# The first triangular inverse: blocks of 16 joined by products on TensorE, and k and q by features from two DMA queues

**Profiler page.** The page is one execution under the profiler, slowest core; times in us unless marked ns, Lnnn a source line. Parts: engine busy times, 40 slices in busy tenths (PEclk is TensorE's granted clock), DMA queues, the critical chain, the costliest instruction groups (busy, mean ns, idle before and its releaser), DMA issues.

```text
span 1009.2 us, 23146 instructions
## 1 busy us (share of the span) xinstructions
PE 986.9 (98%) x9823; PEld 828.3 (82%) x9823; DVE 557.7 (55%) x883; ACT 374.1 (37%) x698; POOL 111.3 (11%) x109
## 2 busy tenths in 40 slices
PE   5899999999999999999999999999999999999998
PEld 4468878897888898888888788889788888888898
DVE  7869764565765444676344495445477443322433
ACT  3345345552324342324343322434132433312433
POOL 4125554450000010000001000001000000000000
PEclk9999999999999999999999999999999999999999
DMA  9248889788965566875557786457666456766662
GB/s 219 77 147 284 287 277 286 246 289 261 268 188 158 168 204 202 233 228 173 160 161 234 210 249 182 153 160 219 192 185 188 142 158 196 225 191 193 192 191 80
DMA packets 88117, 203.34 MB, mean 201 GB/s; under 512 B 11568, under 2 KB 31152, under 8 KB 87536
## 3 DMA queue, kind: packets, MB, share of 16 engines
q1 hardware_dynamic: 87584, 201.56, 65.9%
q10 hardware_dynamic: 432, 0.30, 0.1%
HBM read 166.04 MB, written 31.46 MB: 196 GB/s over the span
## 4 chain that ended last, share of the span: by engine, by line
PE 95%; DVE 3%; issue 1%; DMA 1%; ACT 0%; SPq 0%; POOL 0%; DVEq 0%; POOLq 0%
PE bank L477 29%; PE bank L478 28%; PE bank L479 28%; PE bank L535 2%; PE bank L639 1%; PE bank L560 1%; PE bank L585 1%; PE bank L604 1%; PE bank L591 1%; PE bank L588 1%; PE bank L633 1%; PE bank L636 1%; DMA kq<-in_kq_dram 1%; PE bank L516 0%; PE bank L505 0%
## 5 line engine op out<-in xcount | busy, mean ns | idle before, releaser
L882 ACT CAST g_hi<-g_sb 128x512 fp32r<-128x512 f32 x168 | 104.2, 620 | 243.0 <-DVE g_sb L1161 152.8
L477 PE MATMUL bank<-x_hi,w_two 128*128 128x512 f32 x432 | 169.8, 393 | 0.0
L478 PE MATMUL bank<-x_lo,w_two 128*128 128x512 f32 x432 | 168.5, 390 | 0.0
L479 PE MATMUL bank<-x_hi,w_two 128*128 128x512 f32 x432 | 168.2, 389 | 0.0
L1166 DVE SCALAR_TENSOR_TENSOR g_sb<-f_sb,neg_alpha,e_sb 128x512 f32<-128x512 f32 x96 | 75.7, 789 | 165.4 <-ACT f_sb L877 165.3
L1172 DVE TENSOR_TENSOR g_lo<-g_sb,g_hi 128x512 fp32r<-128x512 f32 x168 | 121.2, 721 | 68.2 <-ACT g_hi L882 67.9
L477 PE MATMUL bank<-w_two,g_hi 128*128 128x384 f32 x384 | 130.8, 341 | 0.0
L479 PE MATMUL bank<-w_two,g_lo 128*128 128x384 f32 x384 | 128.8, 335 | 0.0
L478 PE MATMUL bank<-w_two,g_hi 128*128 128x384 f32 x384 | 128.6, 335 | 0.0
L1161 DVE TENSOR_TENSOR g_sb<-e_sb,bank 128x512 f32<-128x512 f32 x72 | 49.4, 686 | 137.3 <-PE bank L479 137.0
L477 PE MATMUL bank<-m_hi,w_two 128*128 128x512 f32 x288 | 115.8, 402 | 0.0
(11 more groups left out here) (126 smaller groups left out, 1360.2 us busy)
## 6 DMA issues: line engine op xcount, KB each, us to landing
w_two<-split_scratch SPq DMA_DIRECT2D x340, 384.0 KB, 3.5
split_scratch<-w_two SPq DMA_DIRECT2D x68, 384.0 KB, 4.5
v_raw<-in_v_dram SPq DMA_DIRECT2D x12, 384.0 KB, 4.3
out_dram<-o_sb SPq DMA_DIRECT2D x23, 192.0 KB, 3.7
kq<-in_kq_dram SPq DMA_DIRECT2D x10, 384.0 KB, 5.8
k_raw<-in_kr_dram SPq DMA_DIRECT2D x5, 768.0 KB, 6.7
w_ring<-in_win_dram SPq DMA_DIRECT2D x16, 192.0 KB, 4.3
w_ring<-in_wout_dram SPq DMA_DIRECT2D x16, 192.0 KB, 4.4
```

The source lines that it names most:

```text
L477: pe.matmul(dst, lhs_hi, rhs_hi, start=start, stop=False)
L478: pe.matmul(dst, lhs_hi, rhs_lo, start=False, stop=False)
L479: return pe.matmul(dst, lhs_lo, rhs_hi, start=False, stop=stop)
L882: act.copy(g_hi[:, j % GR], g_sb[:, j % GR]).then_inc(gh_ok, 1)
```

**Timings so far.**

| what | value |
|---|---|
| busy share of the span | PE 98%, DVE 55%, ACT 37%, POOL 11% |
| PE busy tenths, the first three of 40 slices of 25.2 us | 5, 8, 9 |
| PE busy in 68 to 90 us, and in 90 to 200 us | 22.00 of 22, and 109.19 of 110 |
| DMA busy share in 0:8, 8:15, 15:23, 23:32, 32:42.3 us | 0.78, 1.08, 1.02, 0.83, 0.00 |
| first product of the first feed-forward unit | at 67.72 us |
| ScalarE's four copies after a group of products of chunk 3 | from 31.58 to 33.26 us |
| gaps after the chain's products, filled by three filler products | 43.81 to 45.13, 46.02 to 47.26 us |

**Computes.**

```python
def _attn_ref(q, k, v, beta):
    k_n = k / (np.linalg.norm(k, axis=-1, keepdims=True) + 1e-06)
    ...
    for t in range(S):
        kt, vt, bt = (k_n[:, :, t], v[:, :, t], beta[:, :, t, None])
        y[:, :, t] = np.einsum('bhd,bhde->bhe', q[:, :, t], state)
        v_old = np.einsum('bhde,bhd->bhe', state, kt)
        state = state + bt[:, :, :, None] * np.einsum('bhd,bhe->bhde', kt, vt - v_old)

def _moe_ref(x, w_a, w_b, w_out):
    return (x @ w_a * (x @ w_b) @ w_out)

def _moe2_ref(x, w_in, w_out, alpha):
    h = x @ w_in
    g = np.maximum(h, 0.0) + alpha * np.minimum(h, 0.0)
    return (g @ w_out)
```

**Modification.** The first pair's blocks of 16 are no longer joined to 32 on VectorE. After R16, VectorE transposes the upper half of the 16-wide inverse (UP) and both halves of the full one (XT); TensorE multiplies the corner block by it (J1); ScalarE copies the product; TensorE multiplies again (J2); VectorE subtracts the result in the transposed inverse. This is done for chunk 0 ahead of its chain and for chunk 1 within the chain of chunk 0. The corner block is prepared by ScalarE (CR) in buffers that GpSimd has cleared. The products GG(2, 1) and GG(3, 1) move from before the solver's last rows into the chains, with banks of their own. Loads of k and q by features for chunks 0 to 3 are split by feature halves between SyncE's and ScalarE's queues. Semaphore declarations and some waits are cut below.

```diff
...
         att, y0_bank, g0_bank = bank[6:8], bank[2:4], (bank[1], bank[4], bank[5], bank[3])
-        spare = bank[0], bank[2]
+        gg_bank = {(3, 0): (bank[0], bank[2]), (2, 1): (bank[1], bank[4]), (3, 1): (bank[4], bank[5])}
+        gg_turn = {(3, 0): 0, (2, 1): 1, (3, 1): 2}
+        j_bank = bank[0], bank[2]
...
         xt = sb("xt", [P, SB, SB])
+        low_rows = sb("low_rows", [P, 1])
+        corner = g_sb[:, 0:2].rearrange("p a (u i) -> p (a u) i", i=SB)
+        turned = g_sb[:, 2:4].rearrange("p a (u i) -> p (a u) i", i=SB)
+        upright = prod[:].rearrange("p b x -> p (b x)")[:, 0:SB * BB].rearrange("p (u c) -> p u c", c=BB)
         r_sb = sb("r_sb", [P, 2, UH, D])
...
         seq += [("LT", 1, 0), ("LT", 1, 1), ("LV", 0), ("LV", 1), ("LK", 1)] + [("WL", n) for n in range(RG)] + [("VS", 0), ("VS", 1)]
-        seq += [("F", 3)] * 9 + [("SQ", 0), ("KS", 0), ("SQ", 1), ("KS", 1), ("KN", 0), ("KI", 0)]
+        seq += [("F", 3)] * 13 + [("SQ", 0), ("KS", 0), ("SQ", 1), ("KS", 1), ("LTA", 0), ("KN", 0), ("LTA", 1), ("KI", 0)]
         seq += [("GK", 0), ("GE", 0, 0), ("GE", 0, 1), ("DG0", 0), ("GK", 1), ("GE", 1, 0), ("GE", 1, 1), ("DG0", 1), ("IN", 0)]
-        seq += [("GQ", 0), ("GQ", 1), ("GC",), ("LOW", 0, EB), ("GG", 2, 0), ("LOW", 0, BB), ("GG", 3, 0), ("GG", 2, 1), ("GG", 3, 1)]
-        for n in range(4, 15):
-            seq += [("F", 3, R16 + n)] * 2
-        for n in range(1, ROWS + 1):
-            seq += [("ROW", 0, n)]
-        seq += [("XT", 0)] + [("F", 3, ROWS)] * 3
+        seq += [("CR",), ("GQ", 0), ("GQ", 1), ("LOW", 0, EB), ("GC",), ("GG", 2, 0), ("GG", 3, 0)]
+        for n in range(1, R16 + 1):
+            seq += [("ROW", 0, n)] + [("F", 3, n)] * (2 * (n > R8))
+        seq += [("UP",), ("J1", 0), ("F", 3, R16), ("F", 3, R16), ("XT", 0), ("J2", 0), ("F", 3, R16), ("F", 3, R16)]
         seq += [("PT", 0, 0, 0), ("PT", 0, 1, 0)]
-        beside0 = {(0, "H2"): [("PT", 0, 1, 1), ("SQ", 2)], (0, "H3"): [("KS", 2)], (0, "HY"): [("XL", 0, 0, T)],
+        beside0 = {(0, "H2"): [("PT", 0, 1, 1), ("J1", 1), ("SQ", 2)], (0, "H3"): [("GG", 2, 1), ("KS", 2)],
+                   (0, "H4"): [("J2", 1)], (0, "HY"): [("XL", 0, 0, T)],
                    (1, "H1"): [("PT", 1, 0, 0), ("WS", 0)], (1, "H2"): [("PT", 1, 1, 0), ("WS", 1), ("SQ", 3)],
-                   (1, "H3"): [("PT", 1, 1, 1), ("WS", 2)], (1, "H4"): [("KS", 3), ("KN", 1), ("WS", 3), ("WT", 0), ("WT", 1)]}
+                   (1, "H3"): [("GG", 3, 1), ("PT", 1, 1, 1), ("WS", 2)], (1, "H4"): [("KS", 3), ("KN", 1), ("WS", 3), ("WT", 0), ("WT", 1)]}
         for c, kinds in enumerate((("H2", "H3", "H4", "HS", "HY"), ("H1", "H2", "H3", "H4", "HY", "HS"))):
             for kind in kinds:
-                seq += [(kind, c)] + [("F", 0, 1)] * (3 * (kind not in ("HS", "HY"))) + beside0.get((c, kind), [])
+                some = 0 if kind in ("HS", "HY") else 1 if (c, kind) in ((0, "H2"), (0, "H3"), (0, "H4"), (1, "H3")) else 3
+                seq += [(kind, c)] + beside0.get((c, kind), []) + [("F", 0 if c else 3, R16)] * some
...
-        def load_kq(queue, p, e):
-            queue.dma_start(kqz(p)[LOW[0], e, 0:4], kq[p, e, 0].rearrange("d s (w t) -> d s w t", t=T)).then_inc(kq_ld[p % 2], 16)
-            queue.dma_start(kqz(p)[LOW[1], e, 0:3], kq[p, e, 1, :, 0:3].rearrange("d s (w t) -> d s w t", t=T)).then_inc(kq_ld[p % 2], 16)
-            queue.dma_start(kqz(p)[LOW[1], e, 4], kq[p, e, 1, :, 3].rearrange("d (w t) -> d w t", t=T)).then_inc(kq_ld[p % 2], 16)
+        def load_kq(queue, p, e, h):
+            if h == 0:
+                queue.dma_start(kqz(p)[LOW[0], e, 0:4], kq[p, e, 0].rearrange("d s (w t) -> d s w t", t=T)).then_inc(kq_ld[p % 2], 16)
+            else:
+                queue.dma_start(kqz(p)[LOW[1], e, 0:3], kq[p, e, 1, :, 0:3].rearrange("d s (w t) -> d s w t", t=T)
+                                ).then_inc(kq_ld[p % 2], 16)
+                queue.dma_start(kqz(p)[LOW[1], e, 4], kq[p, e, 1, :, 3].rearrange("d (w t) -> d w t", t=T)).then_inc(kq_ld[p % 2], 16)
+        def load_kq0(queue, i, e, h):
+            two = slice(1, 4 + h, 2 + h) if i else slice(0, 3, 2)
+            queue.dma_start(kq0[LOW[h], e, two], kq[0, e, h, :, i:i + 3:2].rearrange("d s (w t) -> d s w t", t=T)
+                            ).then_inc((qt0_ld if i else kt0_ld)[e], 16)
...
                     pe.wait_ge(kq_ld[p % 2], 96 * ((p + 1) // 2))
-                    if c == 3:
-                        if g:
-                            pe.wait_ge(sp_free, 2)
-                        bk, filled = spare, (sp_full, sp_full)
+                    if (c, g) in gg_bank:
+                        if (c, g) == (2, 1):
+                            pe.wait_ge(pt0_ok, 3)
+                        elif (c, g) == (3, 1):
+                            pe.wait_ge(sp_free, 4)
+                            pe.wait_ge(pt0_ok, 4)
+                        bk, filled = gg_bank[c, g], (sp_full, sp_full)
                     else:
...
                         else:
-                            pe.wait_ge(sp_free, 4)
+                            pe.wait_ge(j1_ok, 2)
                         pe.wait_ge(solve, st[2] + 1)
                     pe.matmul(bank[st[1]][:, :], warm[:, 0:P], warm[:], start=True, stop=True)
+                elif kind == "J1":
+                    c = st[1]
+                    if c == 0:
+                        pe.wait_ge(sp_free, 2)
+                        pe.wait_ge(corner_ok, 1)
+                        pe.wait_ge(up_ok, 1)
+                    for n in range(c * U, c * U + U):
+                        for i in range(4):
+                            mm = pe.matmul(j_bank[0][quad(i), n * BB:n * BB + BB], corner[quad(i), n, :], upright[quad(i), n, :],
+                                           start=True, stop=True)
+                    mm.then_inc(j1_full, 1)
+                elif kind == "J2":
+                    c = st[1]
+                    pe.wait_ge(j1_ok, c + 1)
+                    if c == 0:
+                        pe.wait_ge(xh16_ok, 1)
+                    for n in range(c * U, c * U + U):
+                        for i in range(4):
+                            mm = pe.matmul(j_bank[1][quad(i), n * BB:n * BB + BB], turned[quad(i), n, :], xt[quad(i), n, BB:SB],
+                                           start=True, stop=True)
+                    mm.then_inc(j2_full, 1)
                 elif kind == "H1":
...
                         pe.wait_ge(solve, NSOL * p + NSOL)
+                        if c < 2:
+                            pe.wait_ge(join_ok, c + 1)
                     bk = in_banks(*st)
...
                         pe.wait_ge(gc_ok, 1)
+                        pe.wait_ge(join_ok, 2)
                         pe.wait_ge(pt0_ok, 3 * c + 3)
...
         def _(act):
+            load_kq0(act, 0, 0, 1)
+            load_kq0(act, 0, 1, 1)
             act.dma_start(beta_all[:].rearrange("p c u -> p (c u)"), beta).then_inc(b_ld, 16)
...
                         act.mul(neg_alpha[:], alpha_cols[:], -1.0).then_inc(na_ok, 1)
+                elif kind == "LTA":
+                    if st[1] == 0:
+                        act.wait_ge(vinit, 4)
+                        for e in range(2):
+                            load_kq0(act, 1, e, 1)
+                    else:
+                        act.wait_ge(padded, 1)
+                        for e in range(2):
+                            load_kq(act, 1, e, 1)
+                elif kind == "CR":
+                    act.wait_ge(dg_ok, 2)
+                    act.wait_ge(dgp_ok, 1)
+                    act.wait_ge(dgv_ok, 1)
+                    act.wait_ge(blank, 2)
+                    act.activation(corner[:, :, BB:SB], dgc[:, :, BB:SB], ACT.Copy, scale=low_rows[:, 0:1]).then_inc(corner_ok, 1)
+                elif kind == "J1":
+                    c = st[1]
+                    act.wait_ge(j1_full, c + 1)
+                    act.copy(turned[:, c * U:c * U + U, 0:BB],
+                             j_bank[0][:, c * U * BB:c * U * BB + U * BB].rearrange("p (u c) -> p u c", c=BB)).then_inc(j1_ok, 1)
                 elif kind == "DG0":
...
                     for hf in range(2):
-                        if c == 3:
-                            act.wait_ge(sp_full, 2 * g + hf + 1)
+                        apart = (c, g) in gg_bank
+                        if apart:
+                            act.wait_ge(sp_full, 2 * gg_turn[c, g] + hf + 1)
                         else:
                             act.wait_ge(*is_full(hf, *st))
-                        bk = (spare if c == 3 else att)[hf][:, :].rearrange("p (w i t) -> p w i t", i=2, t=T)
+                        bk = (gg_bank[c, g] if apart else att)[hf][:, :].rearrange("p (w i t) -> p w i t", i=2, t=T)
                         act.copy(gs(c)[:, UH * hf + UQ * g:UH * hf + UQ * g + UQ], bk[:, :, 0])
                         if hf == 0:
                             ins = act.copy(pt(c)[:, part], bk[:, :, 1])
```

(54 more changed lines are left out.)

**After the run.** The edit cost 0.87% of the run time.

| | before | after |
|---|---|---|
| time, median | 1012.15 us (1012.08 to 1012.84, 4 runs) | 1021.03 us (1019.97 to 1022.51, 4 runs) |
| ratio | | 1.0087, 95% interval 1.007 to 1.0105 |
| profiled span, mean granted clock | 1009.2 us, 0.998 | 1018.2 us, 0.98 |
| first product with the inverse (H2 of chunk 0) | 42.31 us | 41.74 us |
| first product of the first feed-forward unit | 67.72 us | 76.80 us |

What follows compares the result with a forecast made beforehand. TensorE, busy 98% of the span, sets the end, so only the start can give time: 8.5 us saved, 2.6 given back, 0.4 from loads, net 6.3 us, hence 1005.9 us, range 1002.0 to 1009.0.

Steps and rivals of the forecast that it cites:

- what the scheme is worth: Start, before the first product with the inverse: joins moved off VectorE bring it from 42.31 to 33.8 us, 8.5 us less.
- The first stage of the join: Start of the kernel: it waits for chunk 3's features to leave banks 0 and 2, so starts near 28.9 us.
- the second queue earns little: Loads at the start: DMA engines full until about 30 us; an earlier kq load gives 0 to 1.5 us, taken as 0.4.
- about 1.7 us by that: Each join stage on TensorE: 128 records take about 1.7 us, scaled from 64 records in 0.88 to 0.95 us.
- the chain's +2.6 us: Chunk chains: work put into gaps gives back 0.6 us for one join and 1.0 for each of two feature groups.
- the way to the other side: At the joins: two more stalls like TensorE's sequencer stall of 5.80 us before 20.51 would give 1014 us; slower had 0.04.

**Why the prediction was wrong.**

The forecast was 1005.9 us, 6.3 us faster, in the range 1002.0 to 1009.0. The kernel took 1021.03 us, 8.9 us slower.

**The main cause.** The joins on TensorE are 256 small float32 products, 512 records of a load and a product, and TensorE gets through them faster than its instructions arrive. It then stands still (2.02 us after 39.42), its clock falls to 1.2 GHz (granted clock 0.50 over 41.8 to 58.9 us), and the chain from the first product with the inverse to the first feed-forward unit takes 35.06 us instead of 25.41. Issued over the same columns in a quarter of the products, with both queues kept, the kernel took 1012.25 us and the chain 29.03 us. With 64 tiny products in place of one filler product at each of seven places of the old kernel, and nothing else changed, it took 1027.69 us against 1011.45. The second cause is the second queue: the loads of k and q by features land 7 us late, and the join has to wait for them. With one queue and the joins as they are the kernel took 1016.56 us, with one queue and the wide products 1005.33 us. The runs with wide products leave the time of the scheme but not its values, as three of four blocks get the wrong corner.

These runs split the start of the first feed-forward product: the scheme by itself brings it from 67.72 to 61.80 us, the second queue puts it back to 68.95, and the many instructions to 76.80. That is -5.92 + 7.15 + 7.85 = +9.08 us. The two costs overlap: with one queue the instructions cost 11.08 us (72.88 - 61.80), since there no wait for a load hides a part of them, and with all instructions the queue costs 3.92 us (76.80 - 72.88).

**Right in its sum, in part by luck: what the scheme is worth.** Replacing sixteen products and sums on VectorE was put at 8.5 us, with 2.6 us given back in the chain and 0.4 us won by the loads, 6.3 us in all. With one queue and few instructions the gain is 5.92 us at the first feed-forward product. The first product with the inverse, forecast for 33.8 us, came at 33.13; the chain, forecast as 25.4 + 2.6 = 28.0 us, took 28.67. The terms are less good than the sums. The first stage of the join started at 30.64 us and not at 28.9, and the wide stages took 0.65 us each where 1.7 and 1.8 were put, so that 2.49 us passed from there to the first product with the inverse instead of 4.9. The chain had 3.1 us of stalls that the forecast did not have, and ran at a granted clock of 1.00 where the old one had 0.94.

**Wrong: "the second queue earns little", taken as 0.4 us gained.** It lost 7.15 us beside the wide products, and 3.92 us beside the joins as the change has them. The prediction said itself that the DMA engines are full until about 30 us, and that k_raw would share with kq. It did not ask what the loads on ScalarE's queue would stand beside. ScalarE reaches them only behind the squares and norms, at 11.73 to 13.05 us in the changed kernel, and by 11.52 us SyncE has already issued v, the next k_raw and six weight blocks, and issues a seventh then. On one queue these stand behind kq; on two they move at the same time. The features landed at 30.56 us (13.05 + 17.51), and their products started at 30.61 against 23.63. The solver also began later: its first transpose stood at 16.95 us against 14.51, and at 14.39 with the joins and one queue. The loads that it needs now share the engines (beta took 8.8 us to land where it had taken 3.9). In the old kernel this queue alone costs only 1.8 us (1013.3 against 1011.47), because the solver on VectorE, which there ends its last transpose at 45.0 us, covers the late features; the join took that cover away.

A page of the Trainium skill, "DMA: Bandwidth & Descriptors", in "Queues, rings and completion order", says that each DMA engine goes round between the queue rows that have work. The 6.98 us by which the features came later agree with it.

**Wrong: a stage of a join "about 1.7 us by that", and the chain's +2.6 us.** The prediction priced the products by their own time and put nothing for the arrival of their instructions; the chain grew by 9.65 us (35.06 - 25.41) and not by 2.6. The stage itself was cheaper than put: 128 records in 1.26 us. That is what hurts. The stalls come after every 128 records or so; with one queue they ended 3.6 to 3.9 us apart, in the changed kernel at 41.43, 45.33 and 48.73 us, 3.9 and 3.4 apart. So once what stood ready was used up, TensorE was given about 128 records every 3.4 to 3.9 us. A join stage uses this up in 1.26 us. Two of them in a row gave the stall of 2.02 us after 39.42, ahead of the first product with the inverse. The old chain ran 396 records from 47.29 to 58.93 us, which makes 128 in 3.8 us, just slow enough: no stall stands there. The joins and the feature products of the change put it over.

**Half seen: the way to the other side.** The prediction named a stall of TensorE's sequencer of 5.80 us, and put two more of them at the joins at 1014 us, with a chance of 4% for slower. (By its own numbers it would be 1005.9 + 2 x 5.80 = 1017.5 us.) The mechanism was the one that happened, as six stalls of 0.3 to 2.0 us, 6.0 us in all, and not as two long ones. The prediction gave no cause for the stall and so could not say when it would come back. The one it named fell where the DMA share was 1.02; in the changed kernel the share is 0.01 to 0.03 between 36 and 58 us, where four of the six lie. And the prediction did not count the clock: the products with the inverse took 1.49 to 1.50 us at half clock and 0.88 at full.

**How sure this is.** That the number of instructions makes the larger part of the loss is shown by the wide joins: at the same columns the time fell by 11 us with one queue and by about 8 us with two (each against before on its own chip: 5.09 + 6.12 us, and 8.88 - 0.80 us). The tiny products in the old kernel bring the same stalls and cost 16.2 us. That the stalls are waits for code is seen in the profile's instruction queue. Between 33 and 62 us, for the changed kernel and then the kernel before (queue, packets, MB, share):

```profile
q8 instruction: 8, 0.13, 1.8%
```

```profile
q8 instruction: 5, 0.08, 1.2%
```

Each stall of the changed kernel ends 1.3 to 1.5 us after such a packet has landed (us, from the packets' times in the trace):

| the packet starts | it has landed | TensorE goes on | idle before |
|---|---|---|---|
| 39.15 | 40.11 | 41.43 | 2.02 |
| 42.75 | 43.99 | 45.33 | 1.28 |
| 46.38 | 47.27 | 48.73 | 0.30 |
| 53.79 | 54.72 | 56.20 | 0.33 |
| 65.22 | 66.19 | 67.59 | 1.18 |
| 69.70 | 71.55 | 73.02 | 0.92 |

This gives the beat, too: after 41.43 us the next packet started 1.32 us later, took 1.24 us, and TensorE went on 1.34 us after it had landed, 3.90 us in all; after 45.33 us it was 1.05 + 0.90 + 1.46 = 3.4 us. The stall of 5.80 us in the kernel before is of the same kind: its packet landed at 18.86 us, and TensorE went on at 20.51. A packet is 16 KB, and the beat of the stalls is 128 records, which are 256 instructions if each record is one load and one product. Over the whole changed kernel the page has 10308 products and 10318 loads, 80.6 times 256, and 83 packets of this queue; over the kernel before it has twice 9823, 76.7 times 256, and 79 packets. The page "Runtime: NRT & Kernel Launch" of the Trainium skill, in "Instruction fetch mechanics", has blocks of 16 KiB with 256 instructions, which agrees with this beat; it also says that crossing a block is mostly hidden, and here it is not: 2.02 us after 39.42.

The 7.85 us between the two kernels with two queues divide so, as an estimate from the two traces: the first product with the inverse comes 1.82 us later (41.74 against 39.92), about the stall ahead of it; in the chain, which is 6.03 us longer, the stalls are 4.0 us against 3.4, and the two join stages of chunk 1 take 1.26 us each at full clock against 0.65, 1.2 us together; the rest, some 4 us, is what the lower clock cost. In both kernels with all the narrow products of the joins the clock fell at a stall of over 2 us or within 0.4 us of its end and stayed down for 17 to 20 us; with wide joins it stayed up. In the kernel before it also fell once, at 41.9 us, after TensorE had been idle for 1.92 and 1.24 us, but was back at 45.3. Whether the stalls alone keep it down, or the narrow products too, no run here separates.

**What to carry to other kernels.**

Before moving work to TensorE as many small products, count its instructions in each stretch as well as its columns: here 128 records of a load and a product came every 3.4 to 3.9 us, and a stretch that asked for more brought stalls and then the lower clock. Where the DMA engines were full, a second queue gave no bandwidth (198 GB/s over the first 28 us, against 234 with one); it only let later loads of the first queue run beside the urgent ones. And when a change takes away a long stretch, ask what that stretch was hiding: the late features cost 1.8 us under the old solver and 7 us under the new join.

**What was not expected of the hardware.**

- The beat itself: with one queue the stalls of TensorE ended at 31.86, 35.55, 39.18 and 43.12 us, 126 to 128 records apart, with the DMA engines nearly idle (share 0.01 to 0.04 from 32 to 52 us). In the old kernel with the tiny products they were longer, up to 3.11 us.
- A product of 32x32 by 16 columns in the joins went through at 9.8 ns a record (1.26 us for 128) at full clock and 14.8 ns (1.90 us) at half.
- The products of 48 rows by 128 columns took 3.69 us for 64 records in every kernel, at a granted clock of 0.50 in after and of 1.00 by the row of before. But in before the nine first filler products, at 2.60 us, in a stretch whose row also has 1.00, took 4.02 us, about 0.43 us each, where later ones at full clock are 0.23 apart: ahead of its first change in a trace, the granted clock of the rows could not be relied on, and the distance of the fillers was the better clock.
